# A first tile of 384 tokens for the attention and two FFNs, with a reordered start and identity matmuls in it

**Trace summary.** One profiled execution on the slowest core, in us unless ns is written; L12 is line 12 of the kernel. 1 busy time (PEld: TensorE's weight loads), 2 busy tenths in 40 slices (PEclk: granted clock), 3 DMA queues, 4 the chain that ended last, 5 costly groups with the idle time before them and its releaser, 6 DMA issues.

```text
span 1254.3 us, 20890 instructions
## 1 busy us (share of the span) xinstructions
PE 1226.5 (98%) x7088; PEld 1139.4 (91%) x7088; DVE 650.2 (52%) x2088; ACT 579.8 (46%) x1845; POOL 245.4 (20%) x242
## 2 busy tenths in 40 slices
PE   7789999999999999999999999999999999999998
PEld 5688999999999999988888899999999999999997
DVE  5798777666666677766545422323233323233322
ACT  5566666566565577666534522223222222222222
POOL 2566223232323233222135500000000000000000
PEclk9999999999999999999999999999999999999999
DMA  5543222112121131220033310101000001000000
GB/s 110 147 125 98 58 48 52 39 42 55 33 64 32 39 69 37 47 65 9 20 111 112 97 45 13 38 14 38 13 33 19 32 13 39 13 32 14 17 9 26
DMA packets 126094, 60.06 MB, mean 48 GB/s; under 512 B 94247, under 2 KB 118823, under 8 KB 125991
## 3 DMA queue, kind: packets, MB, share of 16 engines
q1 hardware_dynamic: 125991, 58.74, 18.1%
HBM read 46.14 MB, written 12.58 MB: 47 GB/s over the span
## 4 chain that ended last, share of the span: by engine, by line
PE 92%; DVE 4%; issue 1%; ACT 1%; DMA 0%; POOL 0%; SPq 0%; DVEq 0%
PE psum L629 41%; PE psum L648 21%; PE psum L650 20%; PE psum L571 3%; PE psum L595 3%; PE psum L582 2%; PE psum L559 1%; PE psum L558 1%; DVE qk_lo L905 1%; DVE ffn L976 1%; DVE g_lo L987 1%; ACT qk_hi L710 0%; DVE total_e L921 0%; DMA attn<-in_mem_k_dram 0%; DVE pT_lo L934 0%
## 5 line engine op out<-in xcount | busy, mean ns | idle before, releaser
L629 PE MATMUL psum<-x_hi,win_hi 128*128 128x384 f32 (+2 forms) x1024 | 353.8, 345 | 0.0
L629 PE MATMUL psum<-x_lo,win_hi 128*128 128x384 f32 (+2 forms) x1024 | 347.3, 339 | 0.0
L629 PE MATMUL psum<-x_hi,win_lo 128*128 128x384 f32 (+2 forms) x1024 | 345.6, 338 | 0.0
L629 PEld LDWEIGHTS psum<-x_hi,win_hi 128*128 128x128 f32 x1024 | 193.5, 189 | 8.4
L629 PEld LDWEIGHTS psum<-x_lo,win_hi 128*128 128x128 f32 x1024 | 193.4, 189 | 8.3
L629 PEld LDWEIGHTS psum<-x_hi,win_lo 128*128 128x128 f32 x1024 | 193.0, 189 | 3.6
L650 PE MATMUL psum<-g_lo,wout_hi 128*128 128x384 f32 (+2 forms) x512 | 173.6, 339 | 0.0
L650 PE MATMUL psum<-g_hi,wout_lo 128*128 128x384 f32 (+2 forms) x512 | 173.5, 339 | 0.0
L650 PE MATMUL psum<-g_hi,wout_hi 128*128 128x384 f32 (+2 forms) x512 | 173.0, 338 | 0.2 <-DVE g_lo L987 0.2
L465 POOL TENSOR_TENSOR attn<-attn,inv_total 96x256 f32<-96x256 f32 x104 | 88.9, 855 | 358.8 <-DVE inv_total L925 358.8
L766 ACT ACTIVATE g_hi<-ffn 128x384 fp32r<-128x384 f32 x128 | 67.2, 525 | 197.6 <-PE psum L648 196.4
(11 more groups left out here) (104 smaller groups left out, 1851.0 us busy)
## 6 DMA issues: line engine op xcount, KB each, us to landing
attn<-in_k_dram SPq DMA_DIRECT2D x31, 240.0 KB
attn<-in_v_dram SPq DMA_DIRECT2D x31, 240.0 KB
attn<-x_scratch SPq DMA_DIRECT2D x32, 192.0 KB, 2.3
attn<-in_q_dram SPq DMA_DIRECT2D x31, 192.0 KB
out_dram<-result SPq DMA_DIRECT2D x7, 768.0 KB, 3.5
result<-in_moe_w_in_dram SPq DMA_DIRECT2D x16, 256.0 KB, 2.7
result<-in_moe_w_out_dram SPq DMA_DIRECT2D x16, 256.0 KB, 2.8
attn<-in_moe_w_in_dram SPq DMA_DIRECT2D x16, 256.0 KB, 2.8
```

The source lines that it names most:

```text
L629: last = nc.tensor.matmul(dst, w[:, f, kt, :], x[:, mm % 2, kt, 0:n], start=(kt + i == 0), stop=(kt == KT - 1 and i == 2))
```

**Starting point.**

| what | value |
|---|---|
| median of 3 runs | 1256.34 us (1254.38 to 1256.45) |
| profiled execution, its own time | 1256.06 us |
| span in its profile | 1254.3 us |
| PE (TensorE matmul) busy | 1226.5 us, 98% |
| DVE (VectorE) busy | 650.2 us, 52% |
| ACT (ScalarE) busy | 579.8 us, 46% |
| POOL (GpSimd) busy | 245.4 us, 20% |
| chain that ended last | PE 92%, DVE 4%, issue 1%, ACT 1% |
| granted TensorE clock | 1.00 |

**Reference program.**

```python
# attention: chunk 32, left context 16, right context 8, 8 memory keys and values
scores = scale * np.matmul(q_c, k_full.transpose(0, 1, 3, 2))
scores = scores - np.max(scores, axis=-1, keepdims=True)
a = np.exp(scores)
a = a / (np.sum(a, axis=-1, keepdims=True) + 1e-09)
out[:, :, c_start:c_end] = np.matmul(a, v_full)
...
# first FFN: x (3072 x 512), w_in (512 x 2048), w_out (2048 x 512)
h = x @ w_in
r = np.maximum(h, 0.0)
g = s * (r * r) + b
return (g @ w_out).astype(np.float32)
...
# second FFN, with weights of its own
h = x @ w_in
g = h * (1.0 / (1.0 + np.exp(-1.702 * h)))
return (g @ w_out).astype(np.float32)
```

**Patch.** The first FFN tile goes from 288 to 384 tokens and the third from 384 to 288, so the sizes are the same in another order. The first tile's attention grows from 6 halves to 8; the rounds behind the halves go from 3 to 2. In those rounds TensorE transposes q and k of a half later in the order (from the half's own score on), and ScalarE and VectorE follow that. Six identity matmuls of 512 columns are put ahead of the first transposition, and one of 384 columns ahead of each half's transposition of probabilities; their results are overwritten. In the first FFN the high part of w_in is made on ScalarE (first three steps' weights) and GpSimd (the others) instead of GpSimd (first two) and VectorE (the others); that of w_out is made on ScalarE throughout. Three steps' weights are loaded in the start instead of two, through one slot.

```diff
@@ -17,14 +17,15 @@
 NF = 16
 KT = 4
 LAG = 2
-EARLY = 2
+EARLY = 3
+PRE = 2
 LEAD = 4
 
 AFTER = {1: 6, 2: 4}
 MASKED = -3.0e38
 
 
-TILES = ((288, 288, 384, 384, 384, 384, 480, 480), (384,) * 8)
+TILES = ((384, 288, 288, 384, 384, 384, 480, 480), (384,) * 8)
 TMAX = max(max(t) for t in TILES)
 M0 = len(TILES[0])
 MT = M0 + len(TILES[1])
@@ -58,7 +59,7 @@
     if mm >= M0 - 1:
         return []
     last = first_unit(mm + 2) if mm + 2 < M0 else UNITS
-    return list(range(FIRST - 1 if mm == 0 else first_unit(mm + 1), last))
+    return list(range(FIRST - LEAD + PRE if mm == 0 else first_unit(mm + 1), last))
 
 
 def groups():
@@ -89,17 +90,15 @@
     return n - FIRST + 1
 
 
-def w_in_slot(part, f):
+def w_slot(part, f):
     return 0 if not part and f < EARLY else f % 2
 
 
-def w_in_turn(part, f):
+def w_turn(part, f):
     every = [(0, g) for g in range(NF)] + [(1, g) for g in range(NF)]
-    return sum(w_in_slot(*e) == w_in_slot(part, f) for e in every[:every.index((part, f)) + 1])
-
-
-def w_out_turn(part, f):
-    return NF // 2 * part + f // 2 + 1
+    return sum(w_slot(*e) == w_slot(part, f) for e in every[:every.index((part, f)) + 1])
+
+
 
 
 def bass_chunked_attention_two_ffn(nc, q, k, v, mem_k, mem_v, w_in1, w_out1, s, b, w_in2, w_out2, x2_dram, out):
@@ -197,8 +196,7 @@
         w_out_loaded = [sem("w_out_loaded0"), sem("w_out_loaded1")]
         w_hi_in = sem("w_hi_in")
         w_hi_out = sem("w_hi_out")
-        w_hi_early_in = sem("w_hi_early_in")
-        w_hi_early_out = sem("w_hi_early_out")
+        w_hi_first_in = sem("w_hi_first_in")
         w_in_ready = sem("w_in_ready")
         w_out_ready = sem("w_out_ready")
 
@@ -302,6 +300,10 @@
                 sp.dma_start(heads(to[NMEM:P, :]), rows_of(v, batch, window, WIN)).then_inc(loaded, 16)
                 sp.dma_start(heads(to[0:NMEM, :]), rows_of(mem_v, batch, 0, NMEM)).then_inc(loaded, 16)
 
+            def load_first_qk(j):
+                sp.wait_ge(s_transposed, 2 * (j - 1))
+                load_qk(j, slice(0, H), qk_loaded[j % 2])
+
             def load_steady_qk(j):
 
                 if HP * (j - 2) < FIRST:
@@ -312,35 +314,37 @@
 
             def load_steady_v(j):
                 if HP * (j - 1) < FIRST:
-                    sp.wait_ge(s_attended, HALVES)
+
+                    sp.wait_ge(s_attended, 2 * ((FIRST // HP - 1) // 2 * 2 + 1))
                 else:
                     sp.wait_ge(v_ready, nth(HP * j - 1) // HP)
                 load_v(j, v_raw, v_loaded)
 
             def load_w_in(part, f):
 
-                sl = w_in_slot(part, f)
+                sl = w_slot(part, f)
                 if part:
                     sp.wait_ge(w_in_ready, NF + f - 1)
-                elif f == EARLY + 1:
+                elif f == EARLY:
                     sp.wait_ge(s_attended, HALVES)
                 elif f:
-                    sp.wait_ge(w_in_ready, f if f <= EARLY else f - 1)
+                    sp.wait_ge(w_in_ready, f if f < EARLY else f - 1)
                 to = w_raw2[:, sl, 0, :] if part else w_raw[:, sl, 0, :]
                 w = (w_in1, w_in2)[part]
                 sp.dma_start(to.rearrange("p (t c) -> p t c", t=KT),
                              w[:, f * P:(f + 1) * P].rearrange("(t p) c -> p t c", p=P)).then_inc(w_in_loaded[sl], 16)
 
             def load_w_out(part, f):
+                sl = w_slot(part, f)
                 if part:
                     sp.wait_ge(w_out_ready, NF + f - 1)
-                elif f == 1:
+                elif f == EARLY:
                     sp.wait_ge(s_attended, HALVES)
                 elif f:
-                    sp.wait_ge(w_out_ready, f - 1)
-                to = w_raw2[:, f % 2, 1, :] if part else w_raw[:, f % 2, 1, :]
+                    sp.wait_ge(w_out_ready, f if f < EARLY else f - 1)
+                to = w_raw2[:, sl, 1, :] if part else w_raw[:, sl, 1, :]
                 w = (w_out1, w_out2)[part]
-                sp.dma_start(to, w[f * P:(f + 1) * P, :]).then_inc(w_out_loaded[f % 2], 16)
+                sp.dma_start(to, w[f * P:(f + 1) * P, :]).then_inc(w_out_loaded[sl], 16)
 
             def load_x2(i, kt):
                 first = start_of(M0 + i)
@@ -371,21 +375,25 @@
                              ).then_inc(sb_loaded, 16)
             load_qk(1, slice(0, H), qk_loaded[1])
             load_v(0, s_v[0], s_v_loaded[0])
-            sp.wait_ge(s_transposed, 2)
-            load_qk(2, slice(0, H), qk_loaded[0])
+            load_first_qk(2)
             load_v(1, s_v[1], s_v_loaded[1])
             load_w_in(0, 0)
-            load_steady_qk(3)
             load_w_out(0, 0)
+            load_first_qk(3)
             sp.wait_ge(s_attended, 2)
             load_v(2, s_v[0], s_v_loaded[0])
+            load_steady_qk(4)
             load_w_in(0, 1)
-            load_steady_qk(4)
-            load_steady_v(3)
-            load_w_in(0, 3)
+            sp.wait_ge(s_attended, 4)
+            load_v(3, s_v[1], s_v_loaded[1])
             load_w_out(0, 1)
             load_w_in(0, 2)
             load_steady_v(4)
+            load_w_out(0, 2)
+            load_steady_qk(5)
+            load_w_in(0, 3)
+            load_w_out(0, 3)
+            load_steady_v(5)
 
             for mm in range(MT):
                 for f in range(NF):
@@ -403,8 +411,8 @@
                                 load_steady_v(j)
                     if mm == 0 and f + 4 < NF:
                         load_w_in(0, f + 4)
-                    if mm == 0 and f + 2 < NF:
-                        load_w_out(0, f + 2)
+                    if mm == 0 and EARLY < f + 3 < NF:
+                        load_w_out(0, f + 3)
                     if mm == M0 - 1:
                         load_w_in(1, f)
                         load_w_out(1, f)
@@ -423,24 +431,20 @@
 
             def split_w_in(part, f):
                 hi = win_hi[:, f, :, :].rearrange("p t c -> p (t c)")
-                raw = w_raw2[:, f % 2, 0, :] if part else w_raw[:, w_in_slot(part, f), 0, :]
-                if part == 0 and f < EARLY:
-                    pool.wait_ge(w_in_loaded[0], 16 * w_in_turn(part, f))
-                    nc.gpsimd.tensor_copy(hi, raw).then_inc(w_hi_early_in, 1)
-                    pool.wait_ge(w_hi_early_in, f + 1)
+                raw = w_raw2[:, f % 2, 0, :] if part else w_raw[:, w_slot(part, f), 0, :]
+                if part == 0:
+                    if f >= EARLY:
+                        pool.wait_ge(w_in_loaded[w_slot(part, f)], 16 * w_turn(part, f))
+                        nc.gpsimd.tensor_copy(hi, raw).then_inc(w_hi_first_in, 1)
+                    pool.wait_ge(w_hi_first_in, f + 1)
                 else:
-                    pool.wait_ge(w_hi_in, NF * part + f - EARLY + 1)
+                    pool.wait_ge(w_hi_in, f + 1)
                 nc.gpsimd.tensor_tensor(win_lo[:, f, :, :].rearrange("p t c -> p (t c)"), raw,
                                         hi.bitcast(F32), ALU.subtract).then_inc(w_in_ready, 1)
 
             def split_w_out(part, f):
-                raw = w_raw2[:, f % 2, 1, :] if part else w_raw[:, f % 2, 1, :]
-                if part == 0 and f < EARLY:
-                    pool.wait_ge(w_out_loaded[f % 2], 16 * w_out_turn(part, f))
-                    nc.gpsimd.tensor_copy(wout_hi[:, f, :], raw).then_inc(w_hi_early_out, 1)
-                    pool.wait_ge(w_hi_early_out, f + 1)
-                else:
-                    pool.wait_ge(w_hi_out, NF * part + f - EARLY + 1)
+                raw = w_raw2[:, f % 2, 1, :] if part else w_raw[:, w_slot(part, f), 1, :]
+                pool.wait_ge(w_hi_out, NF * part + f + 1)
                 nc.gpsimd.tensor_tensor(wout_lo[:, f, :], raw, wout_hi[:, f, :].bitcast(F32),
                                         ALU.subtract).then_inc(w_out_ready, 1)
 
@@ -466,19 +470,27 @@
                                         inv_total[:, n % 2, :].unsqueeze(2).to_broadcast([QT, 2, P]), ALU.mult
                                         ).then_inc(probs_ready, 1)
 
-            for i in range(HALVES - 1):
-                first_normalize(i)
+            first_normalize(0)
+            first_normalize(1)
+            first_normalize(2)
+            first_normalize(3)
             split_w_in(0, 0)
-            first_normalize(HALVES - 1)
+            first_normalize(4)
+            split_w_out(0, 0)
+            first_normalize(5)
             split_w_in(0, 1)
+            first_normalize(6)
+            split_w_out(0, 1)
+            first_normalize(7)
+            split_w_in(0, 2)
             split_v(FIRST // HP)
-            split_w_out(0, 0)
+            split_w_out(0, 2)
             for mm in range(MT):
                 for f in range(NF):
-                    if mm == 0 and f + 2 < NF:
-                        split_w_in(0, f + 2)
-                    if mm == 0 and 1 <= f < NF:
-                        split_w_out(0, f)
+                    if mm == 0 and f + EARLY < NF:
+                        split_w_in(0, f + EARLY)
```

(63 more changed lines are left out.)

**Forecast.** TensorE was taken to bound the kernel from about 120 us on, VectorE the first tile, chains through other engines the start. 1256 - 8 - 3 - 5 + 2 = 1242 us, stated as 1241 us, 1231 to 1250 in 8 of 10 cases.

**Outcome.** The edit saved 0.83% of the run time.

| kernel | median | ratio to the kernel before (95% interval) |
|---|---|---|
| before | 1255.77 us (1254.38 to 1256.45, 4 runs) | |
| changed | 1244.95 us (1243.7 to 1247.29, 4 runs) | 0.9917 (0.9904 to 0.9929) |

What follows compares the result with a forecast made beforehand.

Steps and rivals of the forecast that it cites:

- The waits for probabilities shrink by 8 us: First tile: more FFN work per step and 16 casts off VectorE shrink TensorE's waits from about 10 us to 2.
- Fast matmuls save 3 us at the start of the FFN: Between 40 and 50 us: identity matmuls and fuller rounds have TensorE fast by then, saving some 3 us.
- Four attention units leave the stage that TensorE bounds, 5 us: Behind the first tile: four units of 10 matmuls, 0.124 us each, leave the TensorE-bound stage, -5 us.
- The start grows by 2 us: Before the first FFN matmul: added rounds at 3.3 us each and six splits, less what fast matmuls return, +2 us.
- The FFN work is the same in sum, since only two tile sizes trade places.: Whole kernel: trading two tile sizes leaves the total FFN work unchanged, so it got no term of its own.
- The way to slower, GpSimd as a new limit of the first tile: First tile: GpSimd's added casts keep the old waits; with a longer start, 1258 us; slower given 0.03.

**Why the prediction was right in its time, and where its reasons were not.**

The prediction was 1241 us (1231 to 1250 us) with 0.93 for faster. The measured time is 1244.95 us, 10.8 us faster than before. The main cause is the size of the first tile: with that alone the kernel took 1246.37 us, and with the old size put back in the changed kernel 1258.79 us. While the first tile runs, the weights are split into high and low parts and four engines hand work to each other; with 288 tokens TensorE does not set the pace of a step there. From the first FFN matmul to the first copied result two steps into the next tile it took 85.8 us with 288 tokens and 87.9 us with 384. The size alone thus put 16.3 us of FFN work (384 matmuls, 0.0425 us each) into 2.1 us more time in that tile, and TensorE's idle time in it fell from 10.3 to 0.8 us. The longer start (the time up to the first FFN matmul) took 6.8 us of the gain back.

Term by term:

- **The waits for probabilities shrink by 8 us.** The prediction gave two reasons: a 384-token step carries a third more FFN work beside the same attention, and VectorE, "the limit" of the first tile, sheds casts of w_in. The first reason is right: with the size alone the waits fell from 9.5 to 0.8 us. The second is wrong, and the rest of the change, of which it is part, brought waits back: in the changed kernel they are 5.7 us. (VectorE had 14 of these casts before and not 16, since GpSimd made the first two.) With 288 tokens first in the changed kernel, moving 13 casts from GpSimd onto VectorE took the time from 1258.8 to 1255.6 us and the waits from 13.6 to 12.6 us, the opposite of what a full VectorE would do; and with all its casts moved to ScalarE the old kernel took 1259.0 us instead of 1255.4 us. VectorE's busy share was read as its own load, but much of it is time in which GpSimd holds its operations up. With GpSimd's subtractions cut to a quarter of their columns the old kernel took 1246.6 us, and the same 238 VectorE operations 62.7 us instead of 74.5 us. That cut also makes the weights ready sooner; but in the old kernel's first tile no wait of TensorE was for weights (10.3 us of idle time: 9.5 for probabilities from VectorE, 0.4 for some from GpSimd, the rest for g). In the 384-token tile the same effect is seen in single operations (the gate, the elementwise product that makes g, took 0.60 us or 1.75 us) but GpSimd's amount of work no longer sets the time: 13 more casts on it changed the time by under 1 us.
- **Fast matmuls save 3 us at the start of the FFN.** They saved nothing. The 18 slow FFN matmuls from 40.5 to 46 us became 8 from 40.6 to 43 us, and 8 more came behind an idle time of 2.4 us that ended at 64 us. Worked out from the spacing of slow and fast ones, the loss was 2.1 us before and 2.5 us after. Without any identity matmul the kernel took 1245.7 us, the same.
- **Four attention units leave the stage that TensorE bounds, 5 us.** Behind the first tile 20.0 us went, of which 16.3 us is the FFN work that moved forward. The 3.7 us left are mostly the units: TensorE ran 34 attention matmuls fewer there, 0.09 us each by the spacing of their starts, 3.1 us. The term was too large, since it took 40 matmuls at 0.124 us, the mean of all matmuls, and those of the units are shorter.
- **The start grows by 2 us.** It stayed at 40.6 us. With the larger tile alone it grew by 6.8 us; the new order and the rest of the change gave 6.7 us back. But the first tile then ran 7.4 us longer than without them (95.3 against 87.9 us). Of that 4.9 us is longer waits for probabilities (5.7 against 0.8 us), 1.2 us slow matmuls, and some 0.7 us (7 matmuls at 0.1 us, an estimate) the front part of an attention unit that the dropped round behind the halves left to the tile; 0.6 us are not settled. So nearly all of the change beyond the tile size comes to 1.4 us, within the intervals. The casts on GpSimd may be part of the longer waits (3.3 us in the profile with them on VectorE); why waits came back was not shown in full.
- **"The FFN work is the same in sum, since only two tile sizes trade places."** True, and the argument could have been built on it: the same work moved from where TensorE is the limit to where it is not. The prediction had this only as a ratio of work per step.

Measured, the four terms are -3.8, +0.4, -3.7 and +0.1 us, together -7.0 us; the span fell by 10.4 us. Of the 3.4 us between, 0.9 us is other idle time of TensorE in the tile (10.3 to 5.7 us in all). The starts of TensorE's matmuls in the two traces account for the other 2.5 us. Some 1.1 us are the ends of waits: the next matmul can start 0.13 us behind one recorded as 0.29 us long, idle time counts only from the recorded end, and ten waits became four. 1.0 us is attention matmuls in the tile, of which fewer are slow and one attention product less falls there. The last 0.5 us is a matter of the mark: before, VectorE's copy came that much later behind TensorE's last matmul of the tile.

That the forecast came within 4 us is partly luck. The waits (8 for 3.8 us), the clock (3 us for nothing) and the units (5 for 3.7 us) were taken 8.9 us too high together; the start, forecast 1.9 us too long, and the 3.4 us that no term held gave 5.3 us of it back. The way to slower, GpSimd as a new limit of the first tile, was not idle: with 288 tokens first the changed kernel's tile took 95.1 us instead of the old kernel's 85.8 us and the kernel 1258.8 us. With the casts back on VectorE that tile still took 90.9 us, so the casts on GpSimd are some 4 us of these 9. The larger tile hid it.

**What to carry to other kernels.**

Where side work paces a stage, give that stage more of the bottleneck's work: of 16.3 us of FFN work moved there from a stage that TensorE fills, 14.2 us went in free here. What comes with the larger stage has to be subtracted (the start grew by 6.8 us), and the gain ends when the engine is full there too (the step from 384 to 480 tokens gave nothing, 1242.4 against 1242.7 us). A high busy share is not a high load: compare the mean time of one operation with that in a calm stretch before counting operations to take away. Before moving an operation from VectorE to GpSimd, look for SBUF-to-SBUF operations of VectorE that it will meet.

**What the runs showed of the hardware.**

- VectorE and GpSimd hold each other up, by about a whole operation of the other. The gate of 384 columns (two inputs in SBUF) took 0.60 us or 1.75 us, a subtraction of GpSimd 1.29 or 1.89 us, in the same tile; VectorE's split of k, which reads PSUM, did not vary with GpSimd's load (284 ns in the kernel before, 283 ns with GpSimd's subtractions cut, while the gate went from 908 to 594 ns).
- TensorE's matmuls ran at two speeds, 0.32 and 0.175 us apart for 384 columns. The granted clock of the changed kernel was 0.50 (1.2 GHz) from 64.00 to 67.30 us, where they were slow, and 1.00 (2.4 GHz) behind it. They fell to the slow speed behind an idle time of 2.37 us that ended at 64.05 us in the changed kernel, and did not behind one of 2.56 us that ended at 57.75 us in the kernel before:

```profile
54.89 0.29 PE L650 MATMUL psum<-g_hi,wout_hi 128*128 128x288 f32 x1
57.75 0.38 PE L582 MATMUL psum<-ident,attn 96*128 96x96 f32 x2 [2.56 <-DVE attn L928]
...
58.44 0.30 PE L650 MATMUL psum<-g_hi,wout_hi 128*128 128x288 f32 x1
```

- On the two levels the Trainium skill, "TensorE: Matmul & The Clock Gate", section "What's actually happening", says that the slow level is the state at rest and that activity lifts it. The trace agrees where identity matmuls filled the gap ahead of the FFN: none of its FFN matmuls was slow.
- The granted clock in the records was 1.00 for the kernel before in its first 46 us, while its matmuls took 415 to 440 ns instead of 280 to 300 ns. There the durations tell the clock and the record does not.
- A faster clock in the start was worth nothing that could be measured (1245.7 us without identity matmuls, 1244.95 us with them): the first FFN matmul came 1.3 us earlier. But clock and time go together between runs: the old kernel with identity matmuls took 1253.3 to 1253.8 us in the four runs with a mean granted clock of 0.994 to 0.996, and 1256.3 to 1259.3 us in the eight with 0.990 to 0.993. Whether the clock is the cause there was not shown.
